# Queries and keys stacked in separate buffers, loaded by one transfer, rows stored from ScalarE's queue

### What is the reference?

```python
# attention, for each batch (4) and head (8), head_dim 48, 768 steps
scale = min(|a|, 0.999) / (|a| + 1e-6);  a = a * scale        # complex decay
for t in range(S):
    S_re, S_im = a_re*S_re - a_im*S_im + outer(k[t], v[t]), a_re*S_im + a_im*S_re
    y[t] = q[t] @ S_re
x = y as rows (3072, 384)
# mixture: rows with x @ w_skip > 0 get gate * relu(x @ w1[e]) @ w2[e] added, e by argmax
# dense:   h = relu(x @ w_in);  out = (h * h) @ w_out
```

### Which lines change?

The over and under tiles become a tile of queries and a tile of keys, loaded by one transfer of 4 KB a partition. The multiplication with the inverse becomes two instructions of half size, written in place. QKu, double-buffered with both kinds in it, becomes Ku and Qu with one buffer each; QKt becomes Kt and Qt with two each. The four stacking transfers of a chunk become eight of half the bytes, four for the keys and four for the queries, each kind with waits of its own. VectorE forms the keys' product where it formed "overs" and the queries' where it formed "unders"; chunk 0's "unders" stood ahead of its inverse. The rows' two stores go from SyncE's queue to ScalarE's, between further() and squared(). Of the eight spreads of decays, the last goes behind the first chunk's stack.

```diff
+            Ku = alloc(two, "Ku", [P, 2, W])
+            Qu = alloc(two, "Qu", [P, 2, W])
+            Kt = alloc(two, "Kt", [P, 2, 2, PAIRS, C])
+            Qt = alloc(two, "Qt", [P, 2, 2, PAIRS, C])
-            QKu = alloc(two, "QKu", [P, 2, 2, 2 * PAIRS, 2, L])
-            QKt = alloc(two, "QKt", [P, 2, 2, PAIRS, 4, L])
...
-            def stack(i):
+            def stack_q(i):
                 u = i % 2
-                sp.wait_ge(s_uu, i + 1)
-                sp.wait_ge(s_ou, i + 1)
+                sp.wait_ge(s_qu, i + 1)
                 if i >= 2:
-                    sp.wait_ge(s_tr, updates(i - 2))
                     sp.wait_ge(s_sc, i - 1)
                     if carries(i - 2):
                         sp.wait_ge(s_cr, carries(i - 2))
                 for h in range(2):
                     for s in range(2):
-                        sp.dma_start(QKt[lanes(s, i), u, h].rearrange("p c b t -> p (c b t)"),
-                                     QKu[lanes(h, i), u, s].rearrange("p a x t -> p (a x t)")).then_inc(s_qk[u], 16)
+                        sp.dma_start(Qt[lanes(s, i), u, h].rearrange("p c t -> p (c t)"), Qu[lanes(h, i), s, :]
+                                     ).then_inc(s_qr[u], 16)
+
+            def stack_k(i):
+                u = i % 2
+                sp.wait_ge(s_ku, i + 1)
+                if i >= 2:
+                    sp.wait_ge(s_tr, updates(i - 2))
+                    sp.wait_ge(s_sc, i - 1)
+                for h in range(2):
+                    for s in range(2):
+                        sp.dma_start(Kt[lanes(s, i), u, h].rearrange("p c t -> p (c t)"), Ku[lanes(h, i), s, :]
+                                     ).then_inc(s_kr[u], 16)
...
-            for b in range(L // SPREAD):
+            for b in range(L // SPREAD - 1):
                 spread(b)
-            load_under(2)
-            load_over(2)
-            stack(0)
+            stack_q(0)
+            stack_k(0)
+            load(2)
+            spread(L // SPREAD - 1)
...
-                load_under(3)
-                load_over(3)
-                stack(1)
+                stack_q(1)
+                stack_k(1)
+                load(3)
                 for i in range(NT):
                     if i + VB - 1 < NT:
                         load_v(i + VB - 1)
+                    if i + 2 < NT:
+                        stack_k(i + 2)
+                    if i + 2 < NT:
+                        stack_q(i + 2)
                     if i + 4 < NT:
-                        load_over(i + 4)
-                    if i >= 1:
-                        store(i - 1)
-                    if i + 2 < NT:
-                        stack(i + 2)
-                    if i + 4 < NT:
-                        load_under(i + 4)
+                        load(i + 4)
...
                     if i + 4 < NT:
                         further(i + 4)
+                    if i >= 1:
+                        store(i - 1)
+                    if i + 4 < NT:
                         squared(i + 4)
...
             def divided(i):
...
-                dve.scalar_tensor_tensor(out=kin[:, :], in0=inv[:, :], scalar=-1.0, in1=ovs[:, u, :],
-                                         op0=ALU.mult, op1=ALU.mult).then_inc(s_kin, 1)
+                for h in range(2):
+                    part = qk[:, u, h, :].rearrange("p (c h t) -> p c h t", c=PAIRS, h=2)[:, :, h]
+                    dve.scalar_tensor_tensor(out=part, in0=inv[:, :].rearrange("p (c h t) -> p c h t", c=PAIRS, h=2)[:, :, h],
+                                             scalar=-1.0, in1=part, op0=ALU.mult, op1=ALU.mult).then_inc(s_kin, 1)
+
+            def keys(i):
+                dve.wait_ge(s_kin, 2 * i + 2)
                 if i >= 1:
+                    dve.wait_ge(s_kr[(i - 1) % 2], 64 * ((i - 1) // 2 + 1))
+                dve.tensor_tensor(Ku[:, :, :], Pc[:, i % 3], bc(qk[:, i % 2, 1, :], 1, 2), ALU.mult).then_inc(s_ku, 1)
+
+            def queries(i):
...
+                    dve.wait_ge(s_qr[(i - 1) % 2], 64 * ((i - 1) // 2 + 1))
+                dve.tensor_tensor(Qu[:, :, :], Pc[:, i % 3], bc(qk[:, u, 0, :], 1, 2), ALU.mult).then_inc(s_qu, 1)
...
                 def turn_waits(i):
-                    pe.wait_ge(s_qk[i % 2], 64 * (i // 2 + 1))
+                    pe.wait_ge(s_kr[i % 2], 64 * (i // 2 + 1))
...
                 def scores(i):
                     u = i % 2
-                    pe.wait_ge(s_qk[u], 64 * (i // 2 + 1))
+                    pe.wait_ge(s_kr[u], 64 * (i // 2 + 1))
+                    pe.wait_ge(s_qr[u], 64 * (i // 2 + 1))
```

More of the change, by code:

```diff
@@ L69, in bc, with build @@
     return a.to_broadcast(shape)
-def build(nc, decay, wide, over, under, v, q, k, v_seq, w_skip, w_gate, w1, w2, w_in, w_out, y):
+def build(nc, decay, wide, qkh, vh, q, k, v, w_skip, w_gate, w1, w2, w_in, w_out, y):
     ctx = ExitStack()
@@ L124, in build @@
             err = alloc(two, "err", [P, W])
-            kin = alloc(two, "kin", [P, W])
-            QKu = alloc(two, "QKu", [P, 2, 2, 2 * PAIRS, 2, L])
-            QKt = alloc(two, "QKt", [P, 2, 2, PAIRS, 4, L])
+            p2 = alloc(two, "p2", [P, W])
             em = alloc(two, "em", [P, 2, 2, DC])
             eb = alloc(two, "eb", [P, 2, DC])
+            Ku = alloc(two, "Ku", [P, 2, W])
+            Qu = alloc(two, "Qu", [P, 2, W])
+            Kt = alloc(two, "Kt", [P, 2, 2, PAIRS, C])
+            Qt = alloc(two, "Qt", [P, 2, 2, PAIRS, C])
             KT = alloc(two, "KT", [P, 2 * PAIRS, P])
@@ L135, in build @@
             parts = alloc(two, "parts", [P, NT, PAIRS, NG])
-            uns = alloc(two, "uns", [P, 2, W])
-            ovs = alloc(two, "ovs", [P, 2, W])
+            qk = alloc(two, "qk", [P, 2, 2, W])
             vs = alloc(two, "vs", [P, VB, PAIRS, 2, HALF])
@@ L141, in build @@
             psq = alloc(two, "psq", [P, 2, W])
-            p2 = alloc(two, "p2", [P, W])
             St = alloc(two, "St", [P, 2, 2, PAIRS, HALF])
@@ L283, in build @@
         s_zg = sem("s_zg")
-        s_un = [sem(f"s_un{u}") for u in range(2)]
-        s_ov = [sem(f"s_ov{u}") for u in range(2)]
+        s_in = [sem(f"s_in{u}") for u in range(2)]
         s_v = [sem(f"s_v{u}") for u in range(VB)]
@@ L295, in build @@
         s_kin = sem("s_kin")
-        s_ou = sem("s_ou")
-        s_uu = sem("s_uu")
+        s_ku = sem("s_ku")
         s_em = sem("s_em")
-        s_qk = [sem(f"s_qk{u}") for u in range(2)]
+        s_qu = sem("s_qu")
+        s_kr = [sem(f"s_kr{u}") for u in range(2)]
+        s_qr = [sem(f"s_qr{u}") for u in range(2)]
         s_tr = sem("s_tr")
@@ L329, in pview @@
             return x[:, :, t0:t1, 0:2, n * PAIRS:(n + 1) * PAIRS].rearrange("p h t s c -> p s c h t")
[L331 to L338, removed]
         s_rc = sem("s_rc")
@@ L497, in _, with load @@
                 load_decay(b)
-            def load_under(i):
+            def load(i):
                 if i >= 2:
[L501 to L507, removed]
+                    sp.wait_ge(s_ku, i - 1)
+                    sp.wait_ge(s_qu, i - 1)
+                sp.dma_start(qk[:, i % 2].rearrange("p x c -> p (x c)"), qkh[i]).then_inc(s_in[i % 2], 16)
             def load_v(i):
@@ L511, in load_v @@
                     sp.wait_ge(s_yy, i - VB + 1)
-                sp.dma_start(vs[:, i % VB].rearrange("p c h e -> p (c h e)"), v[i]).then_inc(s_v[i % VB], 16)
+                sp.dma_start(vs[:, i % VB].rearrange("p c h e -> p (c h e)"), vh[i]).then_inc(s_v[i % VB], 16)
             def lanes(h, i):
                 return half(h) if i < 2 else slice(HALF * h, HALF * h + D)
-            def stack(i):
+            def stack_q(i):
                 u = i % 2
-                sp.wait_ge(s_uu, i + 1)
-                sp.wait_ge(s_ou, i + 1)
+                sp.wait_ge(s_qu, i + 1)
                 if i >= 2:
-                    sp.wait_ge(s_tr, updates(i - 2))
                     sp.wait_ge(s_sc, i - 1)
@@ L540, in _ @@
             for n in range(2):
-                load_over(n)
-                load_under(n)
+                load(n)
             for n in range(VB - 1):
@@ L584, in chunks @@
                         ffn_weights()
-                store(NT - 1)
             def steps():
@@ L600, in block_ @@
                         for n in range(B):
-                            row = v_seq[bass.ds(c + n * NC, 1), bass.ds(b * SB + j, 1), :].rearrange(
+                            row = v[bass.ds(c + n * NC, 1), bass.ds(b * SB + j, 1), :].rearrange(
                                 "o r (j h e) -> (o r) j h e", j=PAIRS, h=2)[:, :, :, 0:D]
@@ L610, in block_ @@
                             sp.dma_start(dst, zo[:, n * PAIRS:(n + 1) * PAIRS, :]).then_inc(s_zo, 16)
-                sp.wait_ge(s_qk[0], 64)
-                sp.wait_ge(s_un[0], 32)
-                sp.wait_ge(s_ov[0], 32)
+                sp.wait_ge(s_qr[0], 64)
+                sp.wait_ge(s_kr[0], 64)
+                sp.wait_ge(s_in[0], 32)
                 for n in range(VB - 1):
@@ L897, in invert @@
```

(52 more changed lines are left out.)

### Where does the old version spend its time?

One profiled execution on the slowest core, in us unless ns is written; L12 is line 12 of the kernel. 1 busy time (PEld: TensorE's weight loads), 2 busy tenths in 40 slices (PEclk: granted clock), 3 DMA queues, 4 the chain that ended last, 5 costly groups with the idle time before them and its releaser, 6 DMA issues.

```text
span 1013.5 us, 15070 instructions
## 1 busy us (share of the span) xinstructions
PE 824.6 (81%) x5092; PEld 749.4 (74%) x5092; DVE 627.4 (62%) x1122; ACT 478.4 (47%) x804; POOL 93.4 (9%) x135
## 2 busy tenths in 40 slices
PE   2455305778868789299999959999999999999998
PEld 1233205767768678289999949999989999999997
DVE  5999997767878685777878754443343333433433
ACT  7877755456655652645656523333333233333221
POOL 4000022000000000133434320000000000000000
PEclk9656657889988799579999979999999999999999
DMA  8711116767776665847576530010010100000000
GB/s 247 227 22 14 23 23 171 189 180 193 199 194 192 182 192 183 316 145 287 198 279 223 194 125 1 1 63 1 1 62 0 39 23 0 32 1 1 32 1 32
DMA packets 80562, 113.67 MB, mean 112 GB/s; under 512 B 33249, under 2 KB 56033, under 8 KB 80129
## 3 DMA queue, kind: packets, MB, share of 16 engines
q1 hardware_dynamic: 77056, 102.42, 34.0%
q0 software_dynamic: 3456, 10.62, 3.1%
HBM read 73.56 MB, written 17.69 MB: 90 GB/s over the span
## 4 chain that ended last, share of the span: by engine, by line
PE 57%; DVE 2%; DMA 1%; issue 1%; SPq 0%; ACT 0%; DVEq 0%; POOL 0%; ACTq 0%; POOLq 0%
PE psD L1666 8%; PE psD L1665 8%; PE psD L1667 8%; PE psT L1665 5%; PE psT L1667 5%; PE psT L1666 5%; PE psS L1665 5%; PE psS L1666 4%; PE psS L1667 4%; PE psY L1667 1%; PE psY L1665 1%; PE psY L1666 1%; DMA xl<-final 1%; PE psX L1713 1%; PE psY L1659 1%
## 5 line engine op out<-in xcount | busy, mean ns | idle before, releaser
L1479 DVE TENSOR_TENSOR r<-rl 128x512 f32<-128x512 f32 x96 | 66.5, 692 | 158.2 <-ACT rl L1060 158.2
L1060 ACT ACTIVATE rl<-psD 128x512 f32<-128x512 f32 x96 | 57.3, 597 | 199.1 <-PE psD L1667 198.1
L1665 PE MATMUL psD<-xlT_hi,wi_hi 128*128 128x512 f32 x288 | 115.2, 400 | 2.3 <-DMA xl<-final 2.3
L1666 PE MATMUL psD<-xlT_lo,wi_hi 128*128 128x512 f32 x288 | 114.1, 396 | 0.0
L1667 PE MATMUL psD<-xlT_hi,wi_lo 128*128 128x512 f32 x288 | 113.1, 393 | 0.0
L1206 DVE TENSOR_TENSOR h_lo<-r,h_hi 128x512 fp32r<-128x512 f32 x96 | 66.5, 692 | 65.9 <-ACT h_hi L1063 65.9
L1063 ACT CAST h_hi<-r 128x512 fp32r<-128x512 f32 x96 | 59.6, 621 | 72.7 <-DVE r L1479 72.7
L1530 PE MATMUL psT<-ident,QKt 128*128 128x128 f32 x160 | 29.0, 340 | 59.1 <-DMA QKt<-QKu 59.1
L1530 PEld LDWEIGHTS psT<-ident,QKt 128*128 128x128 f32 x160 | 22.9, 174 | 62.7 <-DMA QKt<-QKu 47.8
L1665 PE MATMUL psT<-wo_hi,h_hi 128*128 128x384 f32 x192 | 64.9, 338 | 0.0
L1666 PE MATMUL psT<-wo_lo,h_hi 128*128 128x384 f32 x192 | 64.9, 338 | 0.0
(11 more groups left out here) (226 smaller groups left out, 2060.9 us busy)
## 6 DMA issues: line engine op xcount, KB each, us to landing
QKt<-QKu SPq DMA_DIRECT2D x88, 192.0 KB, 3.7
w1r<-in_moe_w SPq DMA_DIRECT2D x9, 1536.0 KB, 6.4
w2r<-in_moe_w SPq DMA_DIRECT2D x8, 1536.0 KB, 7.7
A<-in_decay SPq DMA_DIRECT2D x16, 576.0 KB, 4.8
ovs<-in_over SPq DMA_DIRECT2D x24, 256.0 KB, 4.0
uns<-in_under SPq DMA_DIRECT2D x24, 256.0 KB, 4.1
vs<-in_v SPq DMA_DIRECT2D x24, 256.0 KB, 4.3
rows<-xs SPq DMA_DIRECT2D x24, 192.0 KB, 3.5
```

Of the source, the lines that this page charges most:

```text
L1060: nc.scalar.activation(rl[:, :], bank[4 + n % 2], ACT.Relu).then_inc(s_rl, 1)
L1479: dve.tensor_tensor(r2[:, n % 2, :], rl[:, :], rl[:, :], ALU.mult).then_inc(s_r2, 1)
L1665: pe.matmul(out, left[0], right[0], start=first, stop=False)
L1666: pe.matmul(out, left[0], right[1], start=False, stop=False)
```

### How long did it take before?

| what | value |
| --- | --- |
| median of 3 runs | 1014.04 us (1012.65 to 1014.48) |
| the profiled execution's own time | 1015.23 us |
| its span | 1013.5 us |
| busy over the span: PE, DVE, ACT | 81%, 62%, 47% |
| 180 to 260 us (80 us): PE busy, DVE busy, ACT busy | 66.48, 59.25, 47.75 us |
| the same stretch: granted clock, transfer engines' share | 0.88, 0.68 |
| 260 to 340 us (80 us): PE busy, DVE busy, ACT busy | 64.75, 62.02, 48.13 us |
| the same stretch: granted clock, transfer engines' share | 0.91, 0.71 |
| 420 to 1014 us: PE busy, granted clock | 568.60 us of 594, 0.97 |

### What was predicted before the run?

The prediction took the chunk loop to be short of keys on TensorE, with 1.0 us saved over 20 chunks (20 us) and about 4 to 5 us lost at the start: -15 us, giving 999 us, range 986 to 1012.

### Faster or slower?

New time over old: 0.963, so faster.

The changed kernel takes 977.37 us (median of 4 runs, 973.57 to 978.49) against 1014.26 us before: a ratio of 0.963, 95% interval 0.960 to 0.966. The profiled execution took 978.49 us; its span is 976.7 us.

A forecast was written before the change was run, and what follows sets the result against it.

The forecast's parts named there:

- TensorE was short of keys: Chunk loop, about 160 to 400 us: TensorE waits 42.5 us before the transposes for the transfer stacking QKu into QKt.
- They start about 2.2 us earlier in the one kind of chunk and up to 3.8 us in the other: Chunk loop: transposes start earlier with keys stacked alone and first, 3 us a chunk on average, not all coming through.
- I expect 9.5 us a chunk: 1.0 us saved: Chunk loop: each chunk goes from 10.5 to 9.5 us; 1.0 us saved, 20 times, is 20 us.
- TensorE about 9.1 at full clock: Chunk loop: TensorE's work in a chunk, by the durations, about 9.1 us, limiting how much of the earlier start comes through.
- VectorE's "8.7": Chunk loop: VectorE's work in a chunk, by the durations, 8.7 us, limiting how much of the earlier start comes through.
- The spacing before, put at 10.5 us: Chunk loop before the change: eighteen chunks between 180.0 and 368.7 us, 10.5 us each.
- The stores ahead of the square: Chunk loop, ScalarE: two store issues, 0.43 us each in their old place, now precede the square VectorE's sum waits for.
- About 4 to 5 us back: Start: queries' stack first, second keys product waiting, twelve spread issues before the second stack lose about 4 to 5 us.
- Everything behind the chunks stays: After the chunk loop: no change in time expected.
- The strongest way to the other side: Chunk loop: eight half-size stacks fill the queue 6.5 us, landings slip, 10.8 us a chunk, 1025 us; slower given 0.12.

### Why the prediction had the direction right and the size wrong

The changed kernel took 977.4 us where 999 were forecast, and 1014.3 before. The main cause: the keys are stacked apart from the queries. Before, a loop of latency held the chunks at 10.42 us; I read it as one over two chunks (products, joint stack, transposes, copies, square, sum, products), which fits the sizes below but wasn't tried by itself. The change shortened it in two places at once, and the chunks went to 8.24 us: 43.7 us over 20 chunks. With the keys' stack made to wait for the queries' product and the carried matmuls again, a chunk took 9.30 us and the kernel 995.5 us; with the transposes waiting for the queries' stack as well, a chunk took 10.55 us and the kernel 1025.8 us. So both halves of the separation are needed, about 21 us (185.95 less 164.82) for the earlier start and about 22.5 us (208.5 less 185.95) for the shorter transfer. This split holds in the order in which the waits were put back; the earlier start without the shorter transfer wasn't run.

- **That TensorE was short of keys, and that stacking them alone would help: right.** The wait before the transposes fell from 42.5 us (180 to 370 us) to 8.9 (180 to 350 us), and the old trigger for the keys' stack brought it back in part (18.8 us).
- **"They start about 2.2 us earlier in the one kind of chunk and up to 3.8 us in the other": right in kind.** Making the stack wait for the queries' product alone cost 18 us (995.3 against 977.4). The wait for the carried matmuls, which makes the 3.8 us out of 2.2, added nothing to that (995.5 us with both).
- **The step that failed: "I expect 9.5 us a chunk: 1.0 us saved".** It counted the earlier start and put the shorter way from issue to transposes at nothing, without a reason. The joint stack had to issue and land both kinds, 6.8 us; the keys' half, with the old trigger, took 4.3 us. Those 2.5 us over a loop of two chunks would be 1.25 us a chunk. Measured, a chunk took 9.30 us against 10.42 with the shorter transfer alone, 1.12 us less, and 8.24 with the earlier start on top, another 1.06. That this 1.06 is close to the 1.0 forecast is luck: 1.0 was 3 us of earlier start cut down by the floors judged next.
- **The floor was set too high, too.** "TensorE about 9.1 at full clock" added the printed durations of seven groups, which overlap: after the change, in the chunk from 340.17 us on, they still add up to 9.07 us, while the next set of transposes starts 8.20 us later. With this floor no forecast could have come to 8.24 us, whatever the stack took. The 20 chunks are not all alike: where the carried state isn't multiplied, the next transposes follow after 7.2 us, elsewhere after 8.1 to 9.1, and across a batch's last chunk, which has none, two chunks take 15.8 to 16.9. VectorE's "8.7" has the same fault, by less: after the change it starts to mask the scores every 8.2 us (239.10, 247.31 and 255.53). The spacing before, put at 10.5 us, was read from the first transpose of one set to the last transpose of another; from start to start it is 10.4.
- **The granted clock was left out.** TensorE's waits went with a clock of 0.88 and 0.91 in two stretches of the loop; without them it was 1.00 and 0.96. Where the granted clock was 1.00, after the change, a set of eight transposes took 1.04 to 1.09 us. Before, eight of the loop's eighteen sets from 180 us on took 1.56 to 1.97 us, each behind a wait of 2.2 us or more, as here:

```profile
243.26 1.97 PE L1530 MATMUL psT<-ident,QKt 128*128 128x128 f32 x8 [2.46 <-DMA QKt<-QKu]
```

A set behind 3.45 us took 1.09. After, one of eighteen took over 1.2 us. An estimate from these durations, against 1.09 us each, is 6.4 us over the eight sets, on the transposes alone. The clock rose with the shorter waits; no run holds it fixed, so how much of the 43.7 us came back through it isn't shown.
- **The stores ahead of the square: no cost in the loop.** With them in SyncE's queue a chunk took 8.34 us, in ScalarE's 8.24. The kernel before with its stores in ScalarE's queue took 1015.9 us, as before. The move costs at the end: issued beside 6 MB of weights, a store held its buffer for 11.5 us, and the last copy waited 3.7 us. With the stores back in SyncE's queue, ahead of the weights, the end took 625.3 us in place of 628.3. The Trainium skill, "DMA: Bandwidth & Descriptors", section "Issuing engines are not separate DMA queues", says that transfers started by ScalarE or SyncE run on the same 16 engines and interleave. The trace agrees: the store, issued on a queue of its own, took 11.5 us beside the weights, against 4.9 us as the median of the stores to the same tensor.
- **"About 4 to 5 us back" at the start: 3.5 us measured, as a difference of two larger terms.** With the spread that was named ahead of the first stack, the third set of transposes started at 176.14 us in place of 183.55, and the kernel took 972.5 us; before the change it started at 180.04. So the spread cost 7.4 us, and the rest of the change gained 3.9 where a loss was expected. That the net came close is in part luck.
- **"Everything behind the chunks stays": nearly.** From the last transposes to the end it took 3.3 us more. The held store is the likely reason, but its size isn't settled: of the five other kernels with the stores in ScalarE's queue, three had their last copy wait too (2.7 to 3.5 us) and took 626.4 to 629.1 us, two didn't and took 626.3 and 626.5 us; with the stores in SyncE's queue it was 625.0 and 625.3.
- **The strongest way to the other side did not come.** It put eight half-size issues at 6.5 us and a chunk at 10.8. Four of them took 2.4 us in most chunks (up to 4.0), not 3.2, the queries' landed in 2.4 us and the keys' in 2.9 (medians), and the waits for the single buffers were 1.9 us from 180 to 350 us.

Left open: why the loop took 3.3 us more with the spread moved forward, why the kernel with both waits put back was slower than the one before, and whether the loop runs over two chunks as I read it.

### What carries over to other kernels?

When one transfer brings what is needed at once together with what is needed later, price the split by two terms: how much sooner the urgent part can start, and how much sooner it lands because the rest no longer goes ahead of it or with it. Where a loop is held by latency, take the new floor from start-to-start spacings of groups that follow each other at once, or from the chain, not from a sum of printed durations. When a queue is relieved of its stores, look at what it will issue sooner at the end of the stage, and whose buffer that delays.

### What did the runs show that was not expected?

- One issue of a stack took about 0.6 us in a row of four at 96 KB each (2.43 us in most chunks) and 0.8 us at 192 KB (3.23 us). The transfers with rows of half the length were cheaper to issue and landed sooner (medians of 2.4 and 2.9 us against 3.7).
- The transfer engines, 68% and 71% busy before, were 75% and 77% busy after and moved 233 and 238 GB/s, where they had moved 186 and 195. With twice the number of stacking transfers a chunk still took 2.18 us less.
